# State rows of the last batch turned on TensorE for the routing, the others read earlier

### What is the reference?

```python
# x: 8 batches, 8 heads, 512 tokens, 64; state: 8, 8, 32, 64
a = softmax(x @ state.T * scale);   xread = a @ state     # rows of tokens
a2 = softmax(state @ x.T * scale);  sread = a2 @ x        # rows of state
x = concatenate([xread, sread], axis=2)                   # 8 * (512 + 32) = 4608 rows of 512
xn = x / (norm(x) + 1e-6);  en = emb / (norm(emb) + 1e-6)
logits = xn @ en.T / tau                                  # 8 experts
idx = argmax(logits);  gate = softmax(logits)[idx]
x = gate * (relu(x @ w1[idx]) @ w2[idx])                  # 512 -> 1024 -> 512
h = x @ w_in;  out = (h * clip(h + 3, 0, 6) / 6) @ w_out  # 512 -> 2048 -> 512
```

### What was edited?

Three things are changed. The 32 rows of the last batch are no longer sent into `r_x`: TensorE transposes `sr[q]` whole, and VectorE copies its blocks into the last 32 columns of the turned tile. The other rows are read from DRAM before attention's last stores, into a part of the operand buffer that nothing uses then, with a semaphore of their own (`s_stored`) for the stores of state rows. VectorE instead of ScalarE copies the turned tiles, and the norms of the second tile are made by squaring the turned tile and summing over its partitions with a product against ones on TensorE; those of the first tile are made between the squares of attention.

```diff
--- before.py
+++ after.py
@@ -58,7 +58,6 @@
 SETS = E + HALF
 SCALE = 1.0 / float(np.sqrt(D))
 WORK = 10146
-STORES = 16 * (1 + HQ)
 LAST = SLOT_TILES - 1
 
 
@@ -169,7 +168,7 @@
         r_inv = r(2, SLOT_TILES)
         assert r.at <= results_at, (r.at, results_at)
 
-        r_x = raw[:, 1, :].rearrange("p (t c) -> p t c", t=2)
+        r_x = ops[:, 4096:5120].bitcast(F32).rearrange("p (t c) -> p t c", t=2)
 
         rev_e = sb("rev_e", [P, E])
         upto_e = sb("upto_e", [P, E, E])
@@ -237,12 +236,14 @@
         lg_share, lg_added = sem("lg_share"), sem("lg_added")
         sr_copied = sem("sr_copied")
         x_stored = [sem(f"x_stored{i}") for i in range(2)]
+        s_stored = [sem(f"s_stored{i}") for i in range(2)]
         st_earlier, st_last = sem("st_earlier"), sem("st_last")
         emb_sq, emb_norms, emb_root = sem("emb_sq"), sem("emb_norms"), sem("emb_root")
         emb_steps, emb_ready, zeros_made = sem("emb_steps"), sem("emb_ready"), sem("zeros_made")
         sel_made, mask_filled = sem("sel_made"), sem("mask_filled")
         one_made = sem("one_made")
         state_sq, sumsq_added, row_norms = sem("state_sq"), sem("sumsq_added"), sem("row_norms")
+        turned_last, row_sums = sem("turned_last"), sem("row_sums")
         turned_rows, turned_rows_sb, state_logits = sem("turned_rows"), sem("turned_rows_sb"), sem("state_logits")
         lg_shifted, lg_exp, onehot_made = sem("lg_shifted"), sem("lg_exp"), sem("onehot_made")
         tile_counts, tile_counts_sb, ranks_made = sem("tile_counts"), sem("tile_counts_sb"), sem("ranks_made")
@@ -328,7 +329,7 @@
                 sp.wait_ge(sr_copied, 2 * b + (2 * ahead + q + 1))
                 for h in range(HQ):
                     sp.dma_start(s_rows_b[ahead:][bass.ds(b, 1), q * HQ + h].rearrange("a s d -> (a s) d"), state_read(q, h))\
-                      .then_inc(x_stored[q], 16)
+                      .then_inc(s_stored[q], 16)
 
             load_scores(0, 0)
             load_scores(0, 1)
@@ -357,23 +358,17 @@
             store_state(B - 2, 0)
             store_x(B - 2, 1)
             load_values(B - 1, 1)
+            sp.wait_ge(s_stored[0], 16 * HQ * (B - 1))
+            sp.wait_ge(s_stored[1], 16 * HQ * (B - 2))
+            sp.dma_start(r_x[:, 0], x_rows[XTILES * P:(XTILES + 1) * P, :]).then_inc(st_earlier, 16)
             store_state(B - 2, 1)
             store_x(B - 1, 0)
-
-            sp.wait_ge(x_stored[0], STORES * (B - 1) + 16)
-            sp.wait_ge(x_stored[1], STORES * (B - 1))
-            sp.wait_ge(w_ready, CHUNKS)
+            sp.wait_ge(s_stored[1], 16 * HQ * (B - 1))
             last = P - NS
-            sp.dma_start(r_x[:, 0], x_rows[XTILES * P:(XTILES + 1) * P, :]).then_inc(st_earlier, 16)
             sp.dma_start(r_x[0:last, 1], x_rows[(XTILES + 1) * P:(XTILES + 1) * P + last, :]).then_inc(st_last, 16)
-            for q in range(2):
-                if q == 1:
-                    store_x(B - 1, 1)
-                sp.wait_ge(sr_copied, 2 * B - 1 + q)
-                for h in range(HQ):
-                    c0 = q * QC + h * D
-                    sp.dma_start(r_x[last:P, 1, c0:c0 + D], state_read(q, h)).then_inc(st_last, 16)
-                store_state(B - 1, q)
+            store_state(B - 1, 0)
+            store_x(B - 1, 1)
+            store_state(B - 1, 1)
 
             for j in range(2, SLOT_TILES):
                 first = 0 if j % 4 >= 2 else 1
@@ -480,7 +475,8 @@
 
             pool.wait_ge(tokens_listed, 1)
             for q in range(2):
-                pool.wait_ge(x_stored[q], STORES * B)
+                pool.wait_ge(x_stored[q], 16 * B)
+                pool.wait_ge(s_stored[q], 16 * HQ * B)
 
             def gather_x(j):
                 first = 0 if j % 4 >= 2 else 1
@@ -494,6 +490,7 @@
             for j in range(ahead):
                 gather_x(j)
             for n in range(2):
+                pool.wait_ge(w_ready, CHUNKS - 1 + n)
                 load_early(CHUNKS + n)
             for n in range(CHUNKS):
                 gather_x(ahead + n)
@@ -650,19 +647,42 @@
             col_reads(B - 1, 1)
 
 
-            for t in range(2):
-
-                pe.wait_ge(st_last if t else st_earlier, 16 * (1 + 2 * HQ) if t else 16)
-                for k in range(KD):
-                    mm = pe.transpose(PS[:, t, k * P:(k + 1) * P], r_x[:, t, k * P:(k + 1) * P], ident[:])
-                    if t == 0 and k < 2:
-                        mm.then_inc((tiles_done, pe_m1)[k], 1)
-                mm.then_inc(turned_rows, 1)
-                pe.wait_ge(turned_rows_sb, t + 1)
+            last = P - NS
+
+            def turn_last(q):
+
+                pe.wait_ge(sr_copied, 2 * B - 1 + q)
+                pe.transpose(PS[:, 5 + q, 0:PAIR], sr[q], ident[:]).then_inc(turned_last, 1)
+
+            pe.wait_ge(xr_read, 2 * B)
+            pe.wait_ge(st_earlier, 16)
+            for k in range(KD):
+                mm = pe.transpose(PS[:, 0, k * P:(k + 1) * P], r_x[:, 0, k * P:(k + 1) * P], ident[:])
+                if k < 2:
+                    mm.then_inc((tiles_done, pe_m1)[k], 1)
+            mm.then_inc(turned_rows, 1)
+            turn_last(0)
+            pe.wait_ge(st_last, 16)
+            pe.wait_ge(row_shifted, 2 * B)
+            for k in range(KD):
+                mm = pe.transpose(PS[:, 1, k * P:k * P + last], r_x[0:last, 1, k * P:(k + 1) * P], ident[0:last, 0:last])
+            mm.then_inc(turned_rows, 1)
+            turn_last(1)
+
+            def row_logits(t):
                 for k in range(KD):
                     mm = pe.matmul(PS[:, 2, t * E:(t + 1) * E], r_xT[:, t * KD + k], embT[:, k],
                                    start=(k == 0), stop=(k == KD - 1))
-            mm.then_inc(state_logits, 1)
+                return mm
+
+            pe.wait_ge(turned_rows_sb, 1)
+            row_logits(0)
+            pe.wait_ge(turned_rows_sb, 2 + 2 * QUADS)
+            row_logits(1).then_inc(state_logits, 1)
+            pe.wait_ge(state_sq, 2)
+            for k in range(KD):
+                mm = pe.matmul(PS[:, 3, 0:1], r_sq[:, k * P:(k + 1) * P], one[:], start=(k == 0), stop=(k == KD - 1))
+            mm.then_inc(row_sums, 1)
 
             pe.wait_ge(onehot_made, 1)
             oh = r_oh_bf.rearrange("p t e -> p (t e)")
@@ -943,24 +963,19 @@
             squares(B - 1, 0, (0, 1))
             copy_col_weights(B - 1, 1)
             squares(B - 1, 0, (2, 3))
+            act.wait_ge(st_earlier, 16)
+            act.activation(r_sq, r_x[:, 0], ACT.Square, accum_out=sumsq[:, XTILES, 0:1]).then_inc(state_sq, 1)
+            act.wait_ge(state_sq, 1)
+            act.activation(r_small[:, 1, XTILES:XTILES + 1], sumsq[:, XTILES, 0:1], ACT.Sqrt).then_inc(row_norms, 1)
             squares(B - 1, 1, range(TPB))
 
 
-            def state_tile(t):
-                act.wait_ge(st_last if t else st_earlier, 16 * (1 + 2 * HQ) if t else 16)
-                if t:
-                    act.wait_ge(state_sq, t)
-                act.activation(r_sq, r_x[:, t], ACT.Square, accum_out=sumsq[:, XTILES + t, 0:1]).then_inc(state_sq, 1)
-                act.wait_ge(turned_rows, t + 1)
-                act.activation(r_xT[:, t * KD:(t + 1) * KD].rearrange("p k c -> p (k c)"), PS[:, t, :],
-                               ACT.Copy).then_inc(turned_rows_sb, 1)
-
-            state_tile(0)
+            act.wait_ge(turned_rows_sb, 2 + 2 * QUADS)
+            act.activation(r_sq, r_xT[:, KD:2 * KD].rearrange("p k c -> p (k c)"), ACT.Square).then_inc(state_sq, 1)
             act.wait_ge(sumsq_added, 1)
             act.activation(r_small[:, 1, 0:XTILES], r_small[:, 0, 0:XTILES], ACT.Sqrt).then_inc(row_norms, 1)
-            state_tile(1)
-            act.wait_ge(state_sq, 2)
-            act.activation(r_small[:, 1, XTILES:], sumsq[:, XTILES:, 0], ACT.Sqrt).then_inc(row_norms, 1)
+            act.wait_ge(row_sums, 1)
+            act.activation(r_small[:, 1, XTILES + 1:TILES], PS[:, 3, 0:1], ACT.Sqrt).then_inc(row_norms, 1)
             act.wait_ge(lg_shifted, 1)
             act.activation(r_e, r_d, ACT.Exp).then_inc(lg_exp, 1)
             act.wait_ge(tile_counts, 1)
@@ -1139,7 +1154,7 @@
 
             def rows_out(b, q):
                 g = 2 * b + q
-                wait_count(dve, x_stored[q], STORES * b)
+                wait_count(dve, x_stored[q], 16 * b)
                 wait_count(dve, sq_done, 4 * g - 4)
                 dve.wait_ge(pe_xr, g + 1)
                 reads = xr.rearrange("p a t c -> p (a t) c")
@@ -1177,6 +1192,7 @@
                 dve.reciprocal(crec[:, q:q + 1], csg[:, q:q + 1]).then_inc(col_rec, 1)
                 dve.wait_ge(col_rec, g + 1)
                 dve.wait_ge(pe_sr, g + 1)
+                wait_count(dve, s_stored[q], 16 * HQ * b)
                 dve.tensor_scalar(sr[q], PS[:, 3, 0:PAIR], crec[:, q:q + 1], None, ALU.mult).then_inc(sr_copied, 1)
 
             for q in range(2):
@@ -1208,6 +1224,19 @@
             state_rows(B - 1, 1)
 
 
```

(15 more changed lines are left out.)

### What does the profiler show before the change?

One profiled execution on the slowest core, in us unless ns is written; L12 is line 12 of the kernel. 1 busy time (PEld: TensorE's weight loads), 2 busy tenths in 40 slices (PEclk: granted clock), 3 DMA queues, 4 the chain that ended last, 5 costly groups with the idle time before them and its releaser, 6 DMA issues.

```text
span 1388.1 us, 20493 instructions
## 1 busy us (share of the span) xinstructions
PE 1327.4 (96%) x6719; PEld 1092.4 (79%) x6720; DVE 544.1 (39%) x990; ACT 301.1 (22%) x627; POOL 421.3 (30%) x345
## 2 busy tenths in 40 slices
PE   7883999999999999979999999999999999999998
PEld 4662788888888888857888888888888888888887
DVE  6885221222221222244443344434444344444443
ACT  4763122221221221241111111211111111111111
POOL 3330673665885335767020020100200102001010
PEclk9995999999999999999999999999999999999999
DMA  7991668934554333442010010000100101001000
GB/s 254 331 307 48 219 226 265 226 61 156 165 181 145 104 102 113 148 162 90 1 57 5 1 60 0 32 29 0 60 0 14 47 0 60 0 0 46 1 31 16
DMA packets 60302, 130.58 MB, mean 94 GB/s; under 512 B 11024, under 2 KB 19280, under 8 KB 60272
## 3 DMA queue, kind: packets, MB, share of 16 engines
q1 hardware_dynamic: 36560, 72.40, 15.8%
q0 software_dynamic: 12000, 36.55, 8.9%
q10 hardware_dynamic: 11712, 21.24, 5.2%
HBM read 91.24 MB, written 38.85 MB: 94 GB/s over the span
## 4 chain that ended last, share of the span: by engine, by line
PE 90%; DMA 4%; DVE 3%; issue 1%; SPq 1%; ACT 1%; DVEq 0%; ACTq 0%
PE PS L838 27%; PE PS L848 27%; PE PS L715 15%; PE PS L746 15%; DMA work<-in_x_reads 3%; PE PS L739 2%; PE PS L703 1%; PE PS L819 1%; PE PS L607 1%; PE PS L565 1%; DVE work L1151 0%; DVE work L1271 0%; DVE operands L1311 0%; SPq L375 0%; DMA work<-x_rows,slot_token 0%
## 5 line engine op out<-in xcount | busy, mean ns | idle before, releaser
L848 PE MATMUL PS<-weights,operands 128*128 128x512 f32 x1632 | 395.9, 390 | 0.8 <-DVE work L1340 0.6
L838 PE MATMUL PS<-operands,weights 128*128 128x512 f32 (+1 forms) x1728 | 395.8, 379 | 0.0
L838 PEld LDWEIGHTS PS<-operands,weights 128*128 128x128 f32 x1728 | 315.1, 189 | 61.8
L848 PEld LDWEIGHTS PS<-weights,operands 128*128 128x128 f32 x1632 | 304.0, 188 | 63.5 <-DVE work L1340 1.0
L531 POOL DMA_INDIRECT out<-work,sorted_words x32 | 31.4, 982 | 625.4 <-ACT work L1056 618.0
L1338 DVE TENSOR_SCALAR work<-PS 128x512 f32<-128x512 f32 (+1 forms) x144 | 95.3, 662 | 307.4 <-PE PS L838 307.4
L1050 ACT ACTIVATE operands<-work 128x512 fp32r<-128x512 f32 (+1 forms) x144 | 87.7, 609 | 590.0 <-DVE work L1340 590.0
L715 PE MATMUL PS<-weights,operands 128*128 x888 | 212.3, 395 | 1.1 <-DVE operands L1300 1.1
L746 PE MATMUL PS<-weights,operands 128*128 x888 | 212.1, 394 | 0.8 <-DVE operands L1311 0.8
L715 PEld LDWEIGHTS PS<-weights,operands 128*128 128x128 f32 x888 | 163.9, 188 | 34.8 <-issue 1.3
L746 PEld LDWEIGHTS PS<-weights,operands 128*128 128x128 f32 x888 | 163.9, 188 | 34.3 <-issue 1.0
(11 more groups left out here) (165 smaller groups left out, 795.2 us busy)
## 6 DMA issues: line engine op xcount, KB each, us to landing
raw_weights<-in_w SPq DMA_DIRECT2D x24, 512.0 KB, 3.5
work<-in_w SPq DMA_DIRECT2D x24, 512.0 KB, 3.3
y_slots<-work ACTq DMA_DIRECT2D x41, 256.0 KB, 2.2
x_slots<-work SPq DMA_DIRECT2D x39, 256.0 KB, 3.9
work<-x_slots ACTq DMA_DIRECT2D x39, 256.0 KB, 2.8
work<-in_x_reads SPq DMA_DIRECT2D x16, 577.0 KB, 6.4
work<-in_x_scores SPq DMA_DIRECT2D x16, 576.0 KB, 5.6
raw_weights<-in_w POOLq DMA_DIRECT2D x16, 512.0 KB, 4.4
```

What stands on the lines that cost most here:

```text
L838: mm = pe.matmul(PS[:, up_bank(s, f), 0:n], W[:, c0:c0 + P], y[k][:, 0:n], start=(k == 0 and y is yTh and w == W1H), stop=(k == KD - 1 and ...
L848: return pe.matmul(PS[:, 4 + t, :], g[f % 2][:, t * P:(t + 1) * P], W[:, c0:c0 + DM], start=(f == 0 and g is gh and w == W2H), stop=(f == ...
```

### How long did it take before?

| | |
|---|---|
| time, median of 3 runs | 1388.93 us (1388.2 to 1390.43) |
| the profiled execution | 1389.86 us, span 1388.1 us |
| mean granted TensorE clock | 0.984 |
| TensorE busy | 1327.4 us (96%) |
| VectorE busy | 544.1 us (39%) |
| ScalarE busy | 301.1 us (22%) |
| chain that ended last | TensorE 90%, DMA 4%, VectorE 3%, issue 1% |

### What was predicted before the run?

Taken as the bound: one uncovered routing chain between attention and the first expert product, its gain handed on to the end. Sum 1388.9 - 6.1 + 0.3 = 1383.1 us; predicted 1383.0, between 1380.8 and 1385.5.

### Faster or slower?

Change in run time: -0.36%.

The changed kernel took 1383.82 us (median of 6 runs, 1382.85 to 1387.49) against 1389.51 (1388.2 to 1391.52) for the kernel before: ratio 0.9964, 95% interval 0.9952 to 0.9977. A second comparison, with 10 and 31 runs, gave 1384.82 against 1389.28: 0.997, 0.9959 to 0.998. So 4.5 to 5.7 us were gained. The profiled execution happens to be the longest of its six, 1387.49 us with a span of 1385.7 us; a second trace (1384.18 us, span 1382.4) and a third (1385.21 us, span 1383.5) are therefore read beside it.

The account below looks back on a forecast made before the run.

Parts of the forecast that it names:

- The logits and sums behind the wait: Routing after the copies: second tile's logits, half of 1.87 us, ending near 113.0, then column sums of squares, another 0.95.
- the last steps: End of the routing chain before the all-logits operation: root, guard, reciprocal and logits copy, 1.2 us.
- the 0.3 us allowed for attention: Attention's last groups: two reads of x_rows and one more VectorE wait per group may take back 0.3 us.
- The transfers, waited for in SyncE's queue and then for landing: Between attention and routing: eight transfers issued until 116.23 us, ScalarE waiting 4.13 for the last; these leave the chain.
- The copies on VectorE: After 109.97 us: two turned tiles, about 0.7 and 0.55, then four blocks at about 0.2 each, ending near 112.0.
- The second tile's logits: Routing, after the copies: TensorE's logits of the second tile take half of 1.87 us, ending near 113.0.
- the sums of squares: Routing, after the second tile's logits: column sums of the squares on TensorE take another 0.95 us.
- Root, guard, reciprocal and copy: Routing, after the column sums: these steps take 1.2 us, so the all-logits operation starts near 115.3.
- ScalarE's roots and squares: Beside the copies: with a table load of 1.3 us moved forward, they end near 111.6, just ahead of the copies.
- The early reads and VectorE's extra wait: Attention's last groups: x_rows reads while DMA engines are 89% busy, and one more wait per group; 0.3 us allowed.
- the strongest way to a slower kernel: Attention's 16 groups: value loads delayed 0.45 us per group, attention growing 7 us, time 1390; slower given 0.03.
- What the stretch gains the end gains: Routing to the end: the expert stage keeps TensorE full and hands on the routing chain's gain, 6.1 us.

### Why was the prediction right?

The kernel was forecast at 1383.0 us, within 1380.8 to 1385.5, and measured 1383.8. The main cause is the one it named: the eight small transfers of the last batch's state rows no longer stand between attention and the routing. In the kernel before, 7.8 us passed from the last state rows being scaled to the first transpose that takes them in; in the changed one 0.4. With these transfers alone put back the kernel took 1390.15 us against 1384.82 for the changed one beside it, and the stretch from the last scaled state rows to the first operation over all logits was 12.85 us instead of 6.60.

That the time came within 0.8 us of the forecast is in part luck. The logits and sums behind the wait took longer than forecast (2.4 us at best instead of 1.9) and the last steps less (1.03 instead of 1.2), the 0.3 us allowed for attention isn't seen, and 0.4 us were lost at the end of the program, which nobody had forecast. The forecast's own terms add up to 115.15 us for the first operation over all logits, where it went on with 115.3. A second comparison gave 1384.82 us, a gain of 4.5 instead of 5.7.

- *The transfers, waited for in SyncE's queue and then for landing, hold up the chain.* Right. In the kernel before the stretch took 11.8 us in two traces; with the change 5.7, 6.6 and 7.05 in three. Merely issuing the transfers ahead of the last stores took 1.7 us off the stretch, and the kernel took 1387.23 us: issue and landing themselves, 4.04 us from scaled rows to the first transpose, remain.
- *The copies on VectorE end 2.0 us after the scaling of the last rows ends.* Right: 1.95 us (2.3 from its start). The tiles took 0.68 and 0.54, as sized, and the four blocks 0.97, where 0.8 had been forecast; the first copy is recorded as starting 0.08 us before the scaling ends.
- *The second tile's logits cost half of 1.87 us, and the sums of squares 0.95.* This term was mis-sized, twice over. The row of 1.87 us with eight matmuls in the kernel before is already one tile: each of its four products shows as two. It ran at half clock. At full clock the tile took 1.06, near the forecast for the wrong reason, and the sums 1.38, as the clock fell while they ran; where the clock fell sooner they took 1.48 and 1.84, and in the third trace both tiles' logits, back to back, 3.28 and the sums 1.84. That is why the stretch shrank by 6.1, 5.2 and 4.8 us in the three traces where 6.1 had been forecast. The Trainium skill ("TensorE: Matmul & The Clock Gate", "Part 1: The HAM clock gate") gives 1.2 GHz for an idle and 2.4 GHz for a busy TensorE. The traces show the two levels, 1.00 granted at 111 to 114 us in the first and 0.50 in the others. There TensorE was recorded busy for 2.60 and 3.00 of the 3 us and stayed at half clock, so a busy record alone doesn't mean full clock.
- *Root, guard, reciprocal and copy cost 1.2 us.* Measured 1.03. *ScalarE's roots and squares end ahead of the copies.* Right: the sum over attention's squares starts at 113.21, straight behind the last copy, and the last of attention's squares on ScalarE had ended at 112.33.
- *The early reads and VectorE's extra wait cost attention 0.3 us; the strongest way to a slower kernel was 0.45 us for every group.* Neither is seen. The last rows were scaled at 109.6 and 108.3 us before, at 110.9, 108.1 and 109.25 after; kernels with the same early reads had 106.7 and 112.7. This scatter is larger than what was looked for, and goes both ways.
- *What the stretch gains the end gains.* Nearly. From the all-logits operation to the end it is 1266.7 us in both traces before, 1269.1, 1267.7 and 1267.2 after. Of the 0.5 to 2.4 us, 0.4 arise behind the last product, in every trace with the transposes and in none without, for a reason that no run shows. The largest part of the 2.4 us, 2.0, arises between experts and MLP, where the granted clock was 0.91 in the first trace before and 0.74 in the first after. That the change causes this part wasn't shown.

What wasn't forecast is how the gain divides. The wait to the first transpose fell by 7.4 us, more than the 6.1 of the whole stretch, but what follows it grew from 4.0 us to 5.3, 6.2 and 6.6: copies in six pieces, a product for the sums and, where the clock fell early, a second tile that waits for the first one's logits. With the transfers put back and the early reads kept, the wait was 5.8 us instead of the 7.8 before, since SyncE's queue was free sooner; yet the kernel gained nothing, as 7.1 us followed, both tiles' logits and the sums at half clock. With the transposes kept but the other rows read late again the kernel took 1385.68 us, 0.9 more, which is not clear of the noise: how much the early reads carry once the transfers are gone isn't settled.

### What carries over to other kernels?

Where data that lie in SBUF are sent by several small transfers into another layout on a chain that nothing covers, price the whole run: the issue of each in its queue, what is queued ahead, the landing, and the half clock at which TensorE resumes after the wait. Turning them on TensorE and copying all out took 2.3 us here, where the transfers took 4.0 us to the first transpose at best and 7.8 (109.62 to 117.44 us) in the kernel before. Look also at what is queued behind the wait: with the transfers put back, the first tile's logits, which had run during the wait, stood behind it, and 7.1 us followed instead of 4.0. Before scaling a row of matmuls, count how many of the source's products it holds and at which granted clock it ran.

### What did the runs show of the hardware?

- The same eight recorded matmuls (one tile's logits, 128x8 in f32) took 1.06 us at a granted clock of 1.00 and 1.87 at 0.50. In a chain of small products the clock counts nearly in full.
- Identical code met half clock at different places: from 78 to 84 us the changed kernel was granted 0.50, 0.82 and 0.84 in its three traces, and on its way out of attention the clock fell at 114.7 us once and near 111 twice. Ten runs of it spread over 4.1 us, 31 of the kernel before over 7.1 us.
- Small transfers (32 rows of 64 values) cost SyncE 0.51 to 0.93 us each to issue when they went from SBUF to SBUF. Stores of the same rows to DRAM cost 0.58 for the first of four and 0.42 for the others.
